# One bias table a head for all query tiles, made by ScalarE and GpSimd

**Trace summary.** One profiled execution on the slowest core, in us unless ns is written; L12 is line 12 of the kernel. 1 busy time (PEld: TensorE's weight loads), 2 busy tenths in 40 slices (PEclk: granted clock), 3 DMA queues, 4 the chain that ended last, 5 costly groups with the idle time before them and its releaser, 6 DMA issues.

```text
span 1381.7 us, 21135 instructions
## 1 busy us (share of the span) xinstructions
PE 1360.7 (98%) x7222; PEld 1229.5 (89%) x7222; DVE 878.1 (64%) x1652; ACT 497.8 (36%) x1016; POOL 398.7 (29%) x291
## 2 busy tenths in 40 slices
PE   6999999999999999999999999999999999999999
PEld 5997999999999999999999999999999998888888
DVE  7786777555565655555656655555656578666666
ACT  4783422422333332222333322223333345343332
POOL 3232133322222233322222333322222210233320
PEclk8999999999999999999999999999999999999999
DMA  6321011100000011100000011100000010001102
GB/s 244 119 95 63 1 32 46 47 31 31 32 31 31 30 34 44 45 31 31 31 30 31 31 46 42 35 30 31 31 31 32 31 62 1 31 32 33 44 16 92
DMA packets 18225, 60.72 MB, mean 44 GB/s; under 512 B 2528, under 2 KB 3552, under 8 KB 17120
## 3 DMA queue, kind: packets, MB, share of 16 engines
q1 hardware_dynamic: 17088, 59.52, 12.3%
q10 hardware_dynamic: 1056, 0.28, 0.1%
HBM read 56.64 MB, written 3.15 MB: 43 GB/s over the span
## 4 chain that ended last, share of the span: by engine, by line
PE 95%; DVE 3%; issue 1%; ACT 1%; DMA 0%; POOL 0%; DVEq 0%; ACTq 0%; POOLq 0%
PE bank L1347 15%; PE bank L1346 15%; PE bank L1348 15%; PE bank L1287 14%; PE bank L1290 14%; PE bank L1289 14%; PE bank L1419 3%; PE bank L1404 1%; PE bank L1381 1%; DVE bias L817 0%; PE bank L1238 0%; PE bank L1519 0%; PE bank L1250 0%; DVE bank L991 0%; DVE hid_lo L996 0%
## 5 line engine op out<-in xcount | busy, mean ns | idle before, releaser
L1346 PE MATMUL bank<-w_hi,hid_hi 128*128 128x512 f32 x960 | 374.4, 390 | 1.3 <-DVE hid_lo L996 1.3
L1348 PE MATMUL bank<-w_hi,hid_lo 128*128 128x512 f32 x960 | 373.8, 389 | 0.0
L1347 PE MATMUL bank<-w_lo,hid_hi 128*128 128x512 f32 x960 | 373.7, 389 | 0.0
L1074 DVE SCALAR_TENSOR_TENSOR acc<-bank,prob,acc 128x512 f32<-128x512 f32 x336 | 252.1, 750 | 178.0 <-PE bank L1348 177.6
L394 POOL TENSOR_TENSOR w_lo<-raw_up,w_hi 128x1024 fp32r<-128x1024 f32 x40 | 97.5, 2436 | 801.1 <-ACT w_hi L426 801.1
L1287 PE MATMUL bank<-xT_hi,w_hi 128*128 128x384 f32 x704 | 237.3, 337 | 3.1 <-ACT acc L593 1.2
L1289 PE MATMUL bank<-xT_lo,w_hi 128*128 128x384 f32 x704 | 236.1, 335 | 0.7 <-issue 0.7
L1290 PE MATMUL bank<-xT_hi,w_lo 128*128 128x384 f32 x704 | 236.7, 336 | 0.0
L511 ACT COPY spare<-bank 128x384 f32<-128x384 f32 x72 | 34.5, 479 | 526.9 <-PE bank L1290 526.9
L1346 PEld LDWEIGHTS bank<-w_hi,hid_hi 128*128 128x128 f32 x960 | 180.2, 188 | 37.5 <-issue 1.7
L1348 PEld LDWEIGHTS bank<-w_hi,hid_lo 128*128 128x128 f32 x960 | 180.2, 188 | 37.5
(11 more groups left out here) (134 smaller groups left out, 1601.3 us busy)
## 6 DMA issues: line engine op xcount, KB each, us to landing
raw_up<-w_up SPq DMA_DIRECT2D x40, 512.0 KB, 3.2
raw_dn<-w_down SPq DMA_DIRECT2D x40, 512.0 KB, 3.2
k_sb<-k_band SPq DMA_DIRECT2D x4, 1024.0 KB, 8.5
v_sb<-v_band SPq DMA_DIRECT2D x4, 1024.0 KB, 10.5
y<-acc SPq DMA_DIRECT2D x12, 256.0 KB, 2.0
q_sb<-qT SPq DMA_DIRECT2D x4, 512.0 KB, 6.5
q_sb<-qT SPq DMA_DIRECT2D x4, 256.0 KB, 3.9
k_sb<-k_band SPq DMA_DIRECT2D x2, 512.0 KB, 7.2
```

Of the source, the lines that this page charges most:

```text
L1074: last = nc.vector.scalar_tensor_tensor(out=acc[:, i, :], in0=y, scalar=share, in1=acc[:, i, :], op0=ALU.mult, op1=ALU.add)
L1346: pe.matmul(dst, hi, w2_hi[:, j % 2, f, :], start=(f == 0), stop=False)
L1347: pe.matmul(dst, hi, w2_lo[:, j % 2, f, :], start=False, stop=False)
L1348: last = pe.matmul(dst, lo, w2_hi[:, j % 2, f, :], start=False, stop=(f == 1))
```

**Timings so far.**

| | before |
|---|---|
| median of 3 runs | 1379.36 us (1379.05 to 1381.2) |
| the profiled execution | 1383.79 us, its span 1381.7 us |
| PE busy in the span | 1360.7 us (98%) |
| DVE busy | 878.1 us (64%) |
| ACT busy | 497.8 us (36%) |
| POOL busy | 398.7 us (29%) |
| chain that ended last | PE 95%, DVE 3%, issue 1%, ACT 1% |

**Reference program.**

```
# B, H, S, D = 2, 8, 768, 64; n_global, n_local = 8, 96; float32
scores = scale * q @ k^T
rel = pos[:, None] - pos[None, :]
is_global = pos[None, :] < n_global
is_local  = (rel >= 0) & (rel < n_local)
dist  = where(is_global & ~is_local, n_local, abs(rel))
scores = where(is_global | is_local, scores - slopes[h] * dist, -1e9)
a = softmax(scores) (sum + 1e-9);  x = (a @ v) as [B*S, H*D] = [1536, 512]
# then a mixture of 8 experts (F = 1024), its weights balanced by 8 rounds of
# row and column sums, and a 512 -> 2048 -> 512 layer with h*sigmoid(1.702 h)
```

**Patch.** Distances for both kinds of tile stand in one row of 288 columns, `dist`: own keys, then the 32 first keys, then the keys before the tile; a key that is masked has 2^38 as its distance. One multiplication by the head's slope then makes the head's table. ScalarE makes it for heads 0 to 2, GpSimd for heads 3 to 7, once. Tile 0 reads columns 0 to 127 of it, all others columns 32 to 287; for that the own keys of tiles 1 to 5 are stored rotated by 32 and ahead of the other block, in k and v alike. The load of tiles 1 and 2 becomes two loads, and tile 0's k comes by SyncE's queue, no longer by ScalarE's.

```diff
+FAR = 2.0 ** 38
+COLS = 2 * P + GCOLS
-        bias = sb(band, "bias", [P, H, 2, P])
-        bias0 = sb(band, "bias0", [P, H, P])
...
+        bias = sb(band, "bias", [P, H, COLS])
+        near = sb(band, "near", [P, COLS])
+        wide = sb(band, "wide", [P, COLS])
+        dist = sb(band, "dist", [P, COLS])
+        glob = sb(band, "glob", [P, GCOLS])
...
-        LOADS = (slice(0, 1), slice(1, HALF), slice(HALF, HALF + 1), slice(HALF + 1, QT))
+        LOADS = (slice(0, 1), slice(1, 2), slice(2, HALF), slice(HALF, HALF + 1), slice(HALF + 1, QT))
...
+        BY_ACT = 3
...
-                pool.wait_ge(s_tab, 2)
-
-                step(pool.tensor_scalar(keep[:, 1, :], rel[:, :], n_local, None, ALU.is_lt))
-                step(pool.tensor_scalar(dist[:, 1, :], rel[:, :], 0.0, None, ALU.is_ge))
-                step(pool.tensor_tensor(out=keep[:, 1, :], in0=keep[:, 1, :], in1=dist[:, 1, :], op=ALU.mult))
-                step(pool.tensor_scalar(dist[:, 1, :], rel[:, :], 0.0, None, ALU.add))
...
+                pool.wait_ge(s_tab0, 8)
+                for h in range(BY_ACT, H):
+                    pool.tensor_scalar(bias[:, h, :], dist[:, :], -SLOPE[h] / SCALE, None, ALU.mult)\
+                        .then_inc(s_pbias, 1)
-            act.dma_start(k_sb[:, LOADS[0], :, P:2 * P], k_band[0, :, LOADS[0], :, P:2 * P]).then_inc(s_first, 16)
...
+                act.wait_ge(s_tab0, 8)
+                for h in range(BY_ACT):
+                    nc.scalar.activation(bias[:, h, :], dist[:, :], ACT.Copy, scale=-SLOPE[h] / SCALE)\
+                        .then_inc(s_bias, 1)
...
+            dve.wait_ge(s_tab0, 3)
+            nc.vector.tensor_scalar(wide[:, :], near[:, :], 1.0, -FAR, ALU.subtract, ALU.mult)\
+                .then_inc(s_tab0, 1)
+            nc.vector.tensor_scalar(glob[:, :], glob[:, :], FAR, n_local, ALU.mult, ALU.add).then_inc(s_tab0, 1)
+            dve.wait_ge(s_tab0, 4)
+            nc.vector.tensor_tensor(out=dist[:, :], in0=rel[:, :], in1=wide[:, :], op=ALU.add).then_inc(s_tab0, 1)
+            dve.wait_ge(s_tab0, 6)
+            nc.vector.tensor_tensor(out=dist[:, 0:GCOLS], in0=dist[:, 0:GCOLS], in1=glob[:, :], op=ALU.min)\
+                .then_inc(s_tab0, 1)
+            nc.vector.tensor_copy(dist[:, P + GCOLS:P + 2 * GCOLS], glob[:, :]).then_inc(s_tab0, 1)
...
+                    if n == 0 and h < BY_ACT:
+                        dve.wait_ge(s_bias, h + 1)
+                    elif n == 0:
+                        dve.wait_ge(s_pbias, h - BY_ACT + 1)
+                    table = bias[:, h, GCOLS:COLS] if i else bias[:, h, 0:P]
...
-                def pair_bias(hp):
-
-                    if hp == 0:
-                        dve.wait_ge(s_ptab, 8)
-                        step(nc.vector.tensor_scalar(masked[:, :, :], keep[:, :, :], 1.0, -NEG / SCALE,
-                                                     ALU.subtract, ALU.mult))
-                    for h in (2 * hp, 2 * hp + 1):
-                        last = nc.vector.scalar_tensor_tensor(
-                            out=bias[:, h, :, :], in0=dist[:, :, :], scalar=-SLOPE[h] / SCALE,
-                            in1=masked[:, :, :], op0=ALU.mult, op1=ALU.add)
-                    step(last)
...
-                    if (j + AHEAD) // HP == 1:
-                        pair_bias((j + AHEAD) % HP)
-                    if j + AHEAD < HP:
-                        pair_bias0(j + AHEAD)
...
+    turned = np.concatenate([own[:1], np.roll(own[1:], -GCOLS, axis=1)])
+    band = np.concatenate([turned, before], axis=1)
```

More of the change, by code:

```diff
@@ L91, in attention_moe_ffn @@
         v_sb = sb(att, "v_sb", [P, QT, 2, HD])
-        rel_i = sb(att, "rel_i", [P, P], I32)
-        col_i = sb(att, "col_i", [P, P], I32)
-        rel = sb(att, "rel", [P, P])
+        rel_i = sb(att, "rel_i", [P, COLS], I32)
+        col_i = sb(att, "col_i", [P, P + GCOLS], I32)
+        rel = sb(att, "rel", [P, COLS])
         x_row = sb(att, "x_row", [P, 2, HD])
@@ L154, in attention_moe_ffn @@
         HALF = QT // 2
-        LOADS = (slice(0, 1), slice(1, HALF), slice(HALF, HALF + 1), slice(HALF + 1, QT))
+        LOADS = (slice(0, 1), slice(1, 2), slice(2, HALF), slice(HALF, HALF + 1), slice(HALF + 1, QT))
         s_qk = [sem(f"s_qk{part}") for part in range(len(LOADS))]
         s_v = [sem(f"s_v{part}") for part in range(len(LOADS))]
-        s_first = sem("s_first")
         s_tab0 = sem("s_tab0")
-        s_ptab = sem("s_ptab")
+        s_bias = sem("s_bias")
+        s_pbias = sem("s_pbias")
         s_iota = sem("s_iota")
@@ L282, in load @@
                 tiles = LOADS[part]
-                keys, blocks = (slice(0, 2 * P), slice(0, 2)) if part else (slice(P, 2 * P), slice(1, 2))
+                keys, blocks = (slice(0, 2 * P), slice(0, 2)) if part else (slice(0, P), slice(0, 1))
                 sp.dma_start(q_sb[:, tiles, :, :], qT[b, :, tiles]).then_inc(s_qk[part], 16)
-                if b or part:
-                    sp.dma_start(k_sb[:, tiles, :, keys], k_band[b, :, tiles, :, keys]).then_inc(s_qk[part], 16)
+                sp.dma_start(k_sb[:, tiles, :, keys], k_band[b, :, tiles, :, keys]).then_inc(s_qk[part], 16)
                 sp.dma_start(v_sb[:, tiles, blocks, :], v_band[b, :, tiles, blocks]).then_inc(s_v[part], 16)
[L290 to L293, removed]
+            for part in range(len(LOADS)):
+                load(0, part)
             sp.dma_start(raw_up[:, :, :].rearrange("p k n -> p (k n)"), w_up[0, 0]).then_inc(s_rup, 16)
@@ L299, in _ @@
                 sp.wait_ge(s_pv, 2 + HALF * HP)
-                load(1, 0)
-                load(1, 1)
+                for part in range(3):
+                    load(1, part)
                 sp.wait_ge(s_pv, 2 + 2 * HALF * HP)
-                load(1, 2)
-                load(1, 3)
+                for part in range(3, len(LOADS)):
+                    load(1, part)
             with sp.Else():
                 sp.wait_ge(s_pv, 2 + QT * HP)
[L307 to L310, removed]
+                for part in range(len(LOADS)):
+                    load(1, part)
             def load_weights(e, j):
@@ L332, in _ @@
         def _(pool):
-            nc.gpsimd.iota(rel_i[:, :], pattern=[[-1, P]], base=0, channel_multiplier=1).then_inc(s_iota, 1)
-            nc.gpsimd.iota(col_i[:, :], pattern=[[1, P]], base=0, channel_multiplier=0).then_inc(s_iota, 1)
-            pool.wait_ge(s_iota, 2)
+            nc.gpsimd.iota(rel_i[:, 0:P], pattern=[[-1, P]], base=0, channel_multiplier=1).then_inc(s_iota, 1)
+            nc.gpsimd.iota(rel_i[:, P:P + GCOLS], pattern=[[-1, GCOLS]], base=0, channel_multiplier=1)\
+                .then_inc(s_iota, 1)
+            nc.gpsimd.iota(rel_i[:, P + GCOLS:COLS], pattern=[[-1, P]], base=P, channel_multiplier=1)\
+                .then_inc(s_iota, 1)
+            nc.gpsimd.iota(col_i[:, 0:P], pattern=[[1, P]], base=0, channel_multiplier=0).then_inc(s_iota, 1)
+            nc.gpsimd.iota(col_i[:, P:P + GCOLS], pattern=[[1, GCOLS]], base=0, channel_multiplier=0)\
+                .then_inc(s_iota, 1)
+            pool.wait_ge(s_iota, 5)
             pool.memset(ones[:, :], 1.0).then_inc(s_ones, 1)
@@ L446, in take_last @@
                 def take_last(n, i):
-                    blocks = slice(0, 2) if i else slice(1, 2)
+                    blocks = slice(0, 2) if i else slice(0, 1)
                     act.wait_ge(s_tr, n * HP + (4 + HP))
@@ L468, in _ @@
                             act.wait_ge(s_tt, n * H + (8 + h + 1))
-                            keys = score[:, h, :, :] if i else score[:, h, 1, :]
+                            keys = score[:, h, :, :] if i else score[:, h, 0, :]
                             nc.scalar.activation(keys, keys, ACT.Exp, scale=-1.0,
@@ L705, in step @@
                 dve.wait_ge(s_tab, tab[0])
-            dve.wait_ge(s_iota, 2)
+            dve.wait_ge(s_iota, 5)
             step(nc.vector.tensor_scalar(ident[:, :], rel_i[:, 0:P], 0.0, None, ALU.is_equal))
@@ L729, in _ @@
                                                 in1=fits[:, 1:2], op0=ALU.is_ge, op1=ALU.mult))
-            nc.vector.tensor_scalar(keep0[:, :], col_i[:, :], n_global, None, ALU.is_lt).then_inc(s_tab0, 1)
+            nc.vector.tensor_scalar(glob[:, :], col_i[:, 0:GCOLS], n_global, None, ALU.is_ge).then_inc(s_tab0, 1)
             step(nc.vector.scalar_tensor_tensor(out=fits[:, 3:4], in0=n_local, scalar=BACK + 1.0,
@@ L733, in _ @@
             nc.vector.tensor_copy(banded[:, :], fits[:, 3:4]).then_inc(s_path, 1)
-            dve.wait_ge(s_tab0, 2)
-            nc.vector.tensor_scalar(far[:, :], near[:, :], 0.0, n_local, ALU.is_equal, ALU.mult)\
+            dve.wait_ge(s_tab0, 3)
+            nc.vector.tensor_scalar(wide[:, :], near[:, :], 1.0, -FAR, ALU.subtract, ALU.mult)\
                 .then_inc(s_tab0, 1)
-            nc.vector.tensor_tensor(out=dist0[:, :], in0=rel[:, :], in1=near[:, :], op=ALU.mult)\
-                .then_inc(s_tab0, 1)
[L739 to L747, removed]
```

(37 more changed lines are left out.)

**Predicted.** With VectorE's table work gone, TensorE's own 9.7 us of work between 12 and 25 us was to be the bound; 1379.4 - 3.6 (direct saving) - 2.8 (clock) = 1373.0 us, range 1368.5 to 1376.8.

**Outcome.** About level: a run takes 0.41% less time than it did.

| | before | after |
|---|---|---|
| median of 13 executions each | 1381.20 us (1379.05 to 1388.17) | 1376.02 us (1373.79 to 1378.10) |
| ratio | | 0.9959, 95% interval 0.9946 to 0.9972 |
| the profiled execution, its span | 1383.79 us, 1381.7 us | 1375.61 us, 1373.6 us |
| mean granted TensorE clock in it | 0.996 | 1.000 |

The account below looks back on a forecast made before the run.

Parts of the forecast that it names:

- the base: Time of the kernel before from which the savings were subtracted: 1379.4 us.
- the direct saving: Start, to 25 us: VectorE's table work leaves the chain; 3.3 us, plus 0.7 for tile 0, less about 0.4, 3.6 us.
- its two cases: TensorE's half-rate stretch from 25 to 36 us: near 1375.8 us if the fall is kept, near 1370.6 without it.
- Its smaller part: Tile 0: 0.7 us saved, against about 0.4 us for wider mask operations ahead of the first score.
- tile 0's own tables: VectorE's building of tile 0's bias tables was said to take another 0.5 us of the chain.
- The term of the clock: TensorE at half rate, 25 to 36 us: ten busy microseconds would be five; avoided 55 in 100, about 2.8 us expected.
- GpSimd's tables: Five 288-column tables on GpSimd, estimated at 0.8 us each, the last at 11.6 us; nearly free.
- The slower case: GpSimd's tables late, TensorE idles in tile 0; longer half-rate stretch costs 5 us more, saving 1.5: 1383 us; slower 0.05.

**Why the prediction was right, and where it was off.**

The main cause is that VectorE no longer builds bias tables between 8 and 25 us. With its passes put back alone, into a buffer that nobody reads, the changed kernel took 1380.6 us, 0.9994 of the kernel before. The gain reaches the end by two ways, which the prediction both named: TensorE gets the scores earlier, and it no longer idles enough to lose its clock. The gain was forecast at 6.4 us and measured at 5.2. The time itself, 1376.0 us, is 3.0 above the forecast 1373.0 and 0.8 inside the upper end of the range. Three terms make up the 3.0: the base 1.8, the direct saving 0.6, the clock 0.6.

- **The base held no fall of the clock, and the clock's gain was taken off it.** The prediction started from 1379.4 us, the median of three executions, and subtracted 2.8 for a half-rate stretch that it had seen in a fourth, the profiled one of 1383.8 us. Two of the three took 1379.05 and 1379.36 us, which is what the kernel before takes at a clock of 1.000 (median 1379.0; every execution with a fall took 1380.2 or more). So that gain was counted from a time that had it already. The median of 13 is 1381.2, 1.8 higher. For the same reason its two cases are wrong: without any fall the changed kernel takes 1376.0 us and not 1370.6, and that this is near the 1375.8 forecast for a fall that stays is luck.
- **The direct saving was said to be 3.6 us; it is about 3.** At a granted clock of 1.000 the kernel before takes 1379.0 us (median of 14 executions), and the changed one 1376.0 (of 13; 1376.3 of all 23), so 2.7 to 3.0. The reasoning, that TensorE's own work becomes the bound and caps the 6.8 us that VectorE's passes had in the chain, was right. Its smaller part, 0.7 us saved in tile 0 less 0.4 for wider mask operations, came out: from the arrival of the counts to tile 1's first scores on TensorE it is 7.85 us before and 7.55 after, and a second profile of each kernel gives the same to 0.01. That tile 0's own tables were 0.5 us of the chain was read off one of five such pieces; they are 1.7 us together, so the chain held 8.5 us of table work.
- **Where the rest went.** TensorE opens at its slow rate, and as long as it does, its work on tiles 0 and 1 is the bound once VectorE is fast. With 24 matmuls on the identity run ahead of the work, the changed kernel took 1372.6 us, 6.4 below the 1379.0 of before. The same addition to the kernel before gave no execution below 1378.6 us, because there VectorE is the bound. The two bounds lay one behind the other.
- **The term of the clock had the right trigger and the wrong form.** The prediction took the one half-rate stretch of the profile, worth 5 us, as a property of the kernel and asked only whether it would vanish (55 in 100). It is a distribution: 47 of 61 executions of the kernel before had a fall, and they took from 1380.2 to 1388.4 us; none of 23 executions of the changed kernel had one. Between medians it is worth 2.2 us (1381.2 less the 1379.0 at full clock), between means of the 61 about 4. The expected 2.8 lies near the first by luck, because a chance of one half times 5 us happens to be near it.
- **That TensorE's idle time is the trigger is shown.** With 33 useless transposes put where it was idle, run between 18.5 and 27.3 us, the kernel before, VectorE's passes and all, kept its full clock in ten executions of ten and took 1378.8 us. The idle time is needed for the fall and does not bring it every time: 14 of the 61 had none.
- **GpSimd's tables were sized too low, without effect.** 0.8 us each was estimated, 0.95 was measured (4.74 for five); the last was to end at 11.6 us, ended at 12.3 and was used at 12.49. TensorE was busy with tile 1's scores until 13.7 us in any case. They enter the chain only once TensorE is quick.
- **The slower case did not come.** It needed TensorE idle in tile 0 and a longer half-rate stretch. TensorE's idle time between 8 and 12 us fell from 1.1 to 0.6 us in the profiles, and no execution of the changed kernel had a clock below 1.000.

Why the eight passes and the mask took 6.8 us at all: two passes of 128x256 took 0.75 us with GpSimd idle, and 2.92 and 1.85 us while it subtracted. The Trainium skill says of this (SBUF — State Buffer, section "SBUF: two separate sides") that a VectorE instruction with two SBUF inputs and a GpSimd instruction reading SBUF take a shared pair of ports as "an exclusive lock, not a bandwidth split". The trace agrees: the pair that took 2.92 us ended at 16.76 us, 0.29 us behind the end of GpSimd's 2.38 us subtraction. The mask, 1.18 us at 12.62, likewise ended 0.15 us behind a subtraction of 1.27 us. What the passes would have cost without GpSimd was not run; at 0.75 us a pair the four pairs would take 3.0 us, as an estimate, where they took 6.3.

The Trainium skill (TensorE: Matmul & The Clock Gate, Part 1) says that the window in which TensorE's activity is watched runs freely, so that the moment at which the rate changes differs between executions of one kernel, by 500 ns either way. The runs agree in kind and not in size: the changed kernel left the slow rate at 18.2 us in one execution and at 22.8 in another, and took 1375.6 and 1377.5 us.

**What to carry to other kernels.**

When one engine's extra work near the start is taken away, work out what the next engine needs by itself at the rate that it really has there, not at its later rate; that is what caps the saving. A gap-ridden stretch of TensorE can cost more than its gaps, because the clock may fall behind it, and one profile shows one draw of that: look at the clocks and times of several executions before the stretch is given a price, and take its price off a base that holds it. Table building that VectorE does from SBUF beside a working GpSimd can cost two to four times what it takes alone (1.85 and 2.92 us against 0.75 here).

**What was not expected of the hardware.**

- The slow opening does not show in the granted clock. In the kernel before the profile gives 1.00 from 8 to 20 us, while eight 64x256 matmuls took 2.08 us at 11.6 us and 1.13 us at 15.9. Only the durations tell it:

```profile
11.58 2.08 PE L1384 MATMUL bank<-k_sb,q_sb 64*128 64x256 f32 x8
...
15.86 1.13 PE L1384 MATMUL bank<-k_sb,q_sb 64*128 64x256 f32 x8
```

- With the granted clock at 1.000 in all of 23 executions, the changed kernel still spread over 1373.5 to 1378.1 us. With TensorE run ahead of its work the spread was 0.6 us over five executions, which points to the length of the slow opening.
- A fall came behind a stretch in which TensorE had no single gap longer than 1.5 us (3.3 us idle in all between 12 and 25 us), and lasted 10.2 us although TensorE was then busy throughout.
